# Low halves of two weight matrices on VectorE in whole pieces, state decay from the copied last column, and another order of work at the mixing

**Profiler page.** The page is one execution under the profiler, slowest core; times in us unless marked ns, Lnnn a source line. Parts: engine busy times, 40 slices in busy tenths (PEclk is TensorE's granted clock), DMA queues, the critical chain, the costliest instruction groups (busy, mean ns, idle before and its releaser), DMA issues. The chain is left out here.

```text
span 718.4 us, 13214 instructions
## 1 busy us (share of the span) xinstructions
PE 696.8 (97%) x5537; PEld 667.5 (93%) x5537; DVE 410.3 (57%) x726; ACT 238.8 (33%) x432; POOL 121.9 (17%) x138
## 2 busy tenths in 40 slices
PE   8986999999999999999999999899999999999997
PEld 8976889999999999999999999899989999998996
DVE  6998755646745656656625322286563656556244
ACT  4564722423422424423403313064124104313310
POOL 2224831000011000011100302134022103203000
PEclk9999999999999999999999999999999999999999
DMA  7893111211211212110002200160030021001001
GB/s 207 252 288 90 54 56 54 88 54 54 87 55 54 88 54 87 54 55 28 35 2 78 82 29 34 51 246 1 20 113 1 1 75 58 1 23 45 2 0 67
DMA packets 28300, 48.84 MB, mean 68 GB/s; under 512 B 3024, under 2 KB 14288, under 8 KB 28240
## 3 DMA queue, kind: packets, MB, share of 16 engines
q1 hardware_dynamic: 25040, 43.27, 19.6%
q10 hardware_dynamic: 3200, 4.72, 1.9%
HBM read 38.54 MB, written 9.44 MB: 67 GB/s over the span
## 5 line engine op out<-in xcount | busy, mean ns | idle before, releaser
L47 PE MATMUL ps_m<-uT_h,w_h 128*128 128x384 f32 x288 | 98.5, 342 | 2.1 <-DVE hid_l L522 2.1
L47 PE MATMUL ps_m<-hid_h,w_h 128*128 128x384 f32 x288 | 98.4, 342 | 0.0
L49 PE MATMUL ps_m<-uT_h,w_l 128*128 128x384 f32 x288 | 96.9, 337 | 0.0
L48 PE MATMUL ps_m<-uT_l,w_h 128*128 128x384 f32 x288 | 96.8, 336 | 0.0
L49 PE MATMUL ps_m<-hid_h,w_l 128*128 128x384 f32 x288 | 96.4, 335 | 0.0
L48 PE MATMUL ps_m<-hid_l,w_h 128*128 128x384 f32 x288 | 96.2, 334 | 0.0
L522 DVE SCALAR_TENSOR_TENSOR hid_l<-ps_m,hid_h 128x384 fp32r<-128x384 f32 x96 | 52.1, 555 | 65.4 <-ACT hid_h L41 65.4
L41 ACT ACTIVATE hid_h<-ps_m 128x384 fp32r<-128x384 f32 x96 | 46.9, 490 | 106.6 <-PE ps_m L49 106.2
L292 POOL TENSOR_TENSOR fade<-minus_blocks,fkq 112x384 f32<-112x384 f32 x20 | 26.8, 1340 | 232.1 <-DVE fkq L561 232.1
L47 PE MATMUL psum<-w_sgT_h,vn_h 128*128 128x384 f32 x192 | 64.1, 334 | 0.0
L48 PE MATMUL psum<-w_sgT_l,vn_h 128*128 128x384 f32 x192 | 64.1, 334 | 0.0
(11 more groups left out here) (156 smaller groups left out, 1466.5 us busy)
## 6 DMA issues: line engine op xcount, KB each, us to landing
fkq<-fkq_dram SPq DMA_DIRECT2D x72, 224.0 KB, 2.8
v<-v_rows_dram SPq DMA_DIRECT2D x24, 256.0 KB, 3.6
w_raw<-moe_w_ch_dram SPq DMA_DIRECT2D x8, 576.0 KB, 6.3
x_dram<-stage ACTq DMA_DIRECT2D x8, 576.0 KB, 3.0
out_dram<-o_sb SPq DMA_DIRECT2D x24, 192.0 KB, 1.9
x_a<-x_dram SPq DMA_DIRECT2D x2, 1152.0 KB, 5.6
w_sgT_raw<-moe_w_sgT_dram SPq DMA_DIRECT2D x6, 384.0 KB, 5.2
x_b<-x_dram SPq DMA_DIRECT2D x2, 1152.0 KB, 8.1
```

The costliest lines, as they stand in the source:

```text
L47: nc.tensor.matmul(out, lh, rh, start=start, stop=False)
L48: nc.tensor.matmul(out, lh, rl, start=False, stop=False)
L49: return nc.tensor.matmul(out, ll, rh, start=False, stop=stop)
```

**Timings so far.**

| what | value |
| --- | --- |
| time, median of 3 runs | 722.68 us (721.9 to 723.0) |
| the profiled execution | 721.16 us, span 718.4 us |
| TensorE (PE) busy | 696.8 us, 97% |
| VectorE (DVE) busy | 410.3 us, 57% |
| ScalarE (ACT) busy | 238.8 us, 33% |
| GpSimd (POOL) busy | 121.9 us, 17% |

**Reference program.**

```python
f = 1.0 / (1.0 + np.exp(-f_logit))          # (4, 8, 768, 48)
for t in range(S):
    state = f[:, :, t, :, None] * state + np.einsum('bhd,bhe->bhde', k[:, :, t], v[:, :, t])
    y[:, :, t] = np.einsum('bhd,bhde->bhe', q[:, :, t], state)
x = y as (4, 768, 384)
# first MLP
h = xt @ U @ V                               # xt = x transposed, U (768, 32), V (32, 768)
u = x + h.transpose(0, 2, 1)
x = u + np.maximum(u @ w_ch1, 0.0) @ w_ch2   # w_ch1 (384, 1536), w_ch2 (1536, 384)
# second MLP
h = gelu(x @ w_in); u, v = halves of h
v_s = einsum('ts,bsd->btd', w_sg, layer_norm(v) * g_ln) + b_sg[None, :, None]
out = x + (u * v_s) @ w_out
```

**Patch.** VectorE computes the low half of each of the eight weight pieces in one operation of 1,152 columns, set between its other work; the GpSimd operations for them are gone. `fade` and its matrix are gone: the state is multiplied by the last decay column that GpSimd copies into `ends`. GpSimd makes the low halves of U and V one chunk later, V in two parts, each after a grow_k. At c = 0 the order on VectorE and ScalarE is another: mix comes ahead of grow_k and of exp, and the mask goes behind the additions as before; in other phases grow_k and mask move between the evacuations of hidden tiles.

The diff, without declarations and index helpers:

```diff
@@ -213,7 +206,6 @@
             def load_f(n):
                 if n >= RING:
                     sp.wait_ge(qd_done, n - RING + 1)
-                    sp.wait_ge(fade_done, states_after(n - RING))
                     sp.wait_ge(ends_done, n - RING + 1)
                 sp.dma_start(fkq[:, n % RING, 0, :, :], fkq_in[n // NC, n % NC, :, 0, :, :]).then_inc(f_in[n % RING], 16)
 
@@ -282,15 +274,8 @@
                                         base=0, pattern=[[1, P]], channel_multiplier=-1)\
                     .then_inc(const_ready, 1)
 
-            def fade_of(n):
+            def ends_of(n):
                 pool.wait_ge(decay_done, n + 1)
-                last = fkq[:, n % RING, 0, :, P - 1:P]
-                if n % NC < NC - 1:
-                    unless_first(pool, state_done, states_after(n - 2) if n >= 2 else 0)
-                    if n == 0:
-                        pool.wait_ge(blocks_zero, 3)
-                    nc.gpsimd.tensor_tensor(fade[:, n % 2, :, :], spread(minus_blocks[:, :], 1, HP),
-                                            last.to_broadcast([ROWS, HP, 2 * D]), ALU.mult).then_inc(fade_done, 1)
                 nc.gpsimd.tensor_copy(ends[:, n, :], fkq[:, n % RING, 0, :, P - 1]).then_inc(ends_done, 1)
 
             def lo_of_U():
@@ -298,39 +283,24 @@
                 hi, lo = U_parts[:, :, :, 0, :], U_parts[:, :, :, 1, :]
                 nc.gpsimd.tensor_tensor(lo, U_raw_parts[:, :, :, 1, :], hi.bitcast(F32), ALU.subtract).then_inc(w_lo, 1)
 
-            def lo_of_V():
+            def lo_of_V(half):
                 pool.wait_ge(w_hi, 2)
-                nc.gpsimd.tensor_tensor(Vs[1][:, :], V_raws[1][:, :], Vs[0][:, :].bitcast(F32),
+                cols = slice(half * NT, (half + 1) * NT)
+                nc.gpsimd.tensor_tensor(Vs[1][:, cols], V_raws[1][:, cols], Vs[0][:, cols].bitcast(F32),
                                         ALU.subtract).then_inc(w_lo, 1)
-
-            def lo_of_w1(i):
-                pool.wait_ge(w_hi, 3 + i)
-                for c in range(CT):
-                    raw, hi, lo = [w1_piece(w, i)[:, c, :] for w in (w1_raw, w1_h, w1_l)]
-                    nc.gpsimd.tensor_tensor(lo, raw, hi.bitcast(F32), ALU.subtract).then_inc(w_lo, 1)
-
-            def lo_of_w2(i):
-                pool.wait_ge(w_hi, 7 + i)
-                for c in range(CT):
-                    raw, hi, lo = [w2_piece(w, i)[:, c, :] for w in (w2_raw, w2_h, w2_l)]
-                    nc.gpsimd.tensor_tensor(lo, raw, hi.bitcast(F32), ALU.subtract).then_inc(w_lo, 1)
 
             constants()
             for n in range(CHUNKS):
-                fade_of(n)
+                ends_of(n)
                 if n == 3:
+                    pool.wait_ge(kd_done, 5)
                     lo_of_U()
                 if n == 4:
-                    lo_of_V()
-                if n == NC:
-                    lo_of_w1(0)
-                    pool.wait_ge(filled, G_MIX + 1)
-                    lo_of_w1(1)
-                    lo_of_w1(2)
-                if n == NC + 1:
-                    lo_of_w1(3)
-                    for i in range(4):
-                        lo_of_w2(i)
+                    pool.wait_ge(kd_done, 6)
+                    lo_of_V(0)
+                if n == 5:
+                    pool.wait_ge(kd_done, 7)
+                    lo_of_V(1)
             later["lo_of_weights"](pool)
             later["lo_of_x2"](pool)
 
@@ -425,8 +395,6 @@
                         hi_of_V()
                     if n == 4:
                         hi_of_w1(0)
-                    if n == 5:
-                        hi_of_w1(1)
                 keep_xT(NC - 1)
 
             def weights_between(c, i):
@@ -450,9 +418,9 @@
                 before, behind = share(c)
                 if c == 0 or attending:
                     hi_of_x(n - 1)
-                if attending and n + 2 < CHUNKS:
-                    exp(n + 2)
                 if c == 0:
+                    if a == 1:
+                        hi_of_w1(1)
                     evacuate(b, MIX)
                     if attending:
                         seed(n + 1)
@@ -460,6 +428,9 @@
                         evacuate(b, item)
                         if attending and i == CT - 1:
                             rows_of_kd(n)
+                if attending and n + 2 < CHUNKS:
+                    exp(n + 2)
+                if c == 0:
                     if b:
                         store_x2(b - 1, 1)
                 for i, item in enumerate(before):
@@ -494,10 +465,6 @@
         @block.vector
         def _(dve):
             def constants():
-                nc.vector.memset(minus_blocks[:, :], 0.0).then_inc(blocks_zero, 1)
-                dve.wait_ge(blocks_zero, 1)
-                nc.vector.memset(minus_blocks[0:D, 0:D], -1.0).then_inc(blocks_zero, 1)
-                nc.vector.memset(minus_blocks[64:ROWS, D:2 * D], -1.0).then_inc(blocks_zero, 1)
                 nc.vector.memset(ps_yu[0:ROWS, 1, 0:C], 0.0).then_inc(sums_zero, 1)
                 nc.vector.memset(cap[:, :], 2.0 / DECAY_MIN).then_inc(const_ready, 1)
 
@@ -578,17 +545,25 @@
                 new = ps_yu[0:ROWS, 1, 0:C].rearrange("p (j e) -> p j e", e=2 * D)
                 old = state[:, :, :]
                 dve.wait_ge(y_done, n + 1)
-                dve.wait_ge(fade_done, states_after(n))
+                dve.wait_ge(ends_done, n + 1)
                 if n % NC:
                     nc.vector.tensor_tensor(old, new, old, ALU.add).then_inc(state_added, 1)
                     dve.wait_ge(state_added, sums_after(n))
                     new = old
-                nc.vector.tensor_tensor(old, new, fade[:, n % 2, :, :], ALU.mult).then_inc(state_done, 1)
+                last = ends[:, n, :].rearrange("p (j o) -> p j o", o=1).to_broadcast([ROWS, HP, 2 * D])
+                nc.vector.scalar_tensor_tensor(out=old, in0=new, scalar=-1.0, in1=last,
+                                               op0=ALU.mult, op1=ALU.mult).then_inc(state_done, 1)
 
             def lo_of_x(n):
                 dve.wait_ge(x_hi, n + 1)
                 nc.vector.tensor_tensor(xs[1][:, n % NC, :], y_bank(n)[:, 0:C], xs[0][:, n % NC, :].bitcast(F32),
                                         ALU.subtract).then_inc(x_lo, 1)
+
+            def lo_of_piece(i):
+                dve.wait_ge(w_hi, 3 + i)
+                raw, hi, lo = [(w1_piece if i < 4 else w2_piece)(w, i % 4)
+                               for w in ((w1_raw, w1_h, w1_l) if i < 4 else (w2_raw, w2_h, w2_l))]
+                nc.vector.tensor_tensor(lo, raw, hi.bitcast(F32), ALU.subtract).then_inc(piece_lo, 1)
 
             def largest_by_row():
                 dve.wait_ge(ends_done, CHUNKS)
@@ -615,6 +590,9 @@
                     update_state(n)
                     if n:
                         lo_of_x(n - 1)
+                lo_of_piece(0)
+
+            PIECES = {(0, 1): 2, (0, 4): 3, (0, 6): 4, (1, 1): 5, (1, 2): 6, (1, 3): 7}
 
             def mixed_parts(b):
                 for item in UTS[0:3]:
@@ -635,23 +613,33 @@
                     lo_of_x(n - 1)
                 if goes_on:
                     scan(n + 1)
-                    grow_k(n + 1)
                 if c == 0:
                     evacuate(b, MIX)
+                    if goes_on:
+                        grow_k(n + 1)
                     mixed_parts(b)
-                if attending:
-                    mask(n)
-                if c == 0:
+                    if attending:
+                        mask(n)
+                    if a == 1:
+                        lo_of_piece(1)
                     for item in UTS[3:6]:
                         evacuate(b, item)
-                for item in before:
+                for i, item in enumerate(before):
                     evacuate(b, item)
+                    if c and goes_on and i == 0:
+                        grow_k(n + 1)
+                    if c and attending and i == 1:
+                        mask(n)
+                    if a == 1 and (c, i) in PIECES:
+                        lo_of_piece(PIECES[c, i])
                 if goes_on:
                     decay_q(n + 1)
                 for i, item in enumerate(behind):
                     evacuate(b, item)
                     if attending and i == 0:
                         update_state(n)
+                    if a == 1 and (c, len(before) + i) in PIECES:
+                        lo_of_piece(PIECES[c, len(before) + i])
                 if (a, c) == (B, 1):
                     largest_by_row()
                 if (a, c) == (B, 2):
@@ -701,8 +689,8 @@
                         i = item[2]
                         if c == 0:
                             pe.wait_ge(*emptied(b, group(item) - 4))
-                        if b == 0 and c == 0:
-                            pe.wait_ge(w_lo, w1_lo(i // 3))
+                        if b == 0:
+                            pe.wait_ge(piece_lo, 1)
```

(13 more changed lines are left out.)

**Predicted.** TensorE, busy in 97% of the span, was taken as the bound, so time could come only from its waits or slower running. The terms 2 + 5 + 3.5 - 2 + 1.5 = 10 us gave 712.5 us, range 709.5 to 717.

**Outcome.** Run time went down by 1.7%.

The kernel after the change takes 710.83 us (median of 4 runs, 708.4 to 711.01); before, in the same rounds, 722.65 us (721.9 to 723.0). The ratio is 0.9827, with a 95% interval of 0.9805 to 0.9848: 11.8 us faster.

The account below looks back on a forecast made before the run.

Parts of the forecast that it names:

- The first six chunks: Lone chunks before the mixing, paced by VectorE: without fade and low halves of weights on GpSimd, about 2 us off.
- The first mixing: TensorE's idle stretch nearly closes as 4.3 us of scans and 0.7 of grow_k leave from ahead of mix: about 5 us.
- The gap at 88 to 92 us: TensorE busy 1.89 us, then clock 0.71, since GpSimd works on w_ch2 until 93.9; pieces on VectorE come earlier: about 3.5 us.
- stalls by the eight pieces on VectorE: Eight pieces put some 10 us on VectorE within 35 us; hidden tiles, masks, second piece sometimes late: 2 us taken back.
- The later mixings: Mixings of later entries have shorter waits; moving grow_k (0.69 us) should free about 1.5 us in all.

**Why the prediction was right in its sum, and which of its steps were not.**

The main cause: low halves computed on GpSimd read SBUF while VectorE had operations with two SBUF inputs to do, and held these up (four scans took 5.65 us instead of 1.36); TensorE then waited for VectorE's results, 4.88 us at the first mixing and 2.11 us in the second phase, and ran at a lower clock behind each wait. With only the low halves of w_ch1 and w_ch2 put back on GpSimd the kernel took 719.73 us, 8.9 us of the gain of 11.8. With GpSimd subtractions that nobody waits for it took 715.94 us, and with GpSimd fills of nearly the same busy time, which only write, 710.16 us. So 5.1 us come from reading beside VectorE alone, not from the amount of work on GpSimd and not from late data. For the rest of the 8.9 us the traces speak: with the low halves on GpSimd one scan of 0.39 us took 8.79 us, TensorE waited 5.35 us for the evacuation behind it, and it waited for no low half of a weight. The Trainium skill, in "SBUF — State Buffer", section "Who interferes with whom", has the same rule: a VectorE instruction with two SBUF inputs contends with a GpSimd instruction that reads SBUF, and not with one that only writes. The traces agree: four scans took 5.65 us beside reads and 1.36 us beside fills.

Point by point, by the two traces, which differ by 13.3 us in span:

- The first six chunks, which run alone ahead of the first mixing, were forecast to gain 2 us from the missing fade and the missing low halves. They gained 2.2 us (2.00 + 0.24). But fade by itself cost nothing: put back alone, it left 709.14 us and chunks of 7.15 us. The low halves of U and V, which still run on GpSimd, had held up two state multiplications (1.27 and 2.08 us instead of 0.56), since fade ran ahead of them. With U and V at their old places and no fade, 0.9 us came back. The other 1.3 us appear only in the kernel before, where fade runs ahead of them too.
- The first mixing was forecast at 5 us, from 4.3 us of scans and 0.7 us of grow_k; that the clock would stay high was said, but nothing was put down for it. By TensorE's own products the stretch gained 6.1 us. The wait accounts for 4.8, and its reason held. The clock accounts for the other 1.4: from the first product with V to the first hidden product TensorE needed 4.07 us at a clock granted at 0.57 from 63 to 67 us, and needs 2.71 at full speed. This term was missing.
- The gap at 88 to 92 us was forecast at 3.5 us, because GpSimd finishes the low halves of w_ch2 only at 93.9 us. It gained 3.8 us, but the reason was wrong, so the size was luck. TensorE waited 2.11 us for an evacuation by VectorE, and the first product with w_ch2 starts only at 96.70, after the low halves were done. VectorE was late because four scans and a grow_k took 5.3 us instead of 2.05, beside GpSimd's subtractions. The wait was worth 2.1 us and the lower clock behind it 1.6: TensorE started its next products 0.32 us apart instead of 0.17.
- Two us were taken back for stalls by the eight pieces on VectorE. That did not happen: TensorE is busy without a gap from 58 to 98 us, and the 10.8 us of pieces fell into time in which VectorE had been idle or held.
- The later mixings were forecast at 1.5 us. The second and third gained 0.7 us each, 1.4 in all. With the order of before put back the kernel took 713.83 us (711.28 to 720.65), 3.0 us more; about 1.1 us of the loss in its trace come from a high half of a weight piece that ScalarE then had to do ahead of `mix`, so the order, the first mixing included, is worth some 2 us.

The measured terms add up to 2.2 + 6.1 + 3.8 + 1.4 = 13.5 us, near the 13.3 of the traces. The forecast of 10 fell short by the 2 us of stalls that did not come, and by the 1.1 us by which the first mixing was put too low. The median moved less, by 11.8 us, because the profiled execution was the shortest of the four (708.4 us; the others took 710.8 to 711.0). A profile at 711.1 us, that of the run with fills, needs 362.9 us from VectorE's last decay operation of the attention to the end instead of 361.4, with TensorE's clock granted at 0.83 in the 10 us that hold most of its 2.2 us wait at the start of the second MLP, where the profile of 708.4 us shows 1.00. The profiles of all eight kernels (before, after and the six experiments) fall into these two groups, four at 361.4 and four at 362.9 to 363.0 us, whatever was changed. The other runs of the kernel after the change were not profiled; that they have the longer stretch is likely but not shown.

In the traces, counted from the fourth chunk to the last, the low halves of w_ch1 and w_ch2 put back cost 9.0 us and the order put back 3.1; with the 2.2 us of the first six chunks that is 14.3 us, against 13.5 for all of it. Without the 1.1 us of the high half it is 13.2.

**What to carry to other kernels.**

When a VectorE operation of known length is now and then two to twenty times as long, look at what GpSimd reads at that moment: that time counts as busy and hides in the mean of the group. Work on GpSimd that "costs nothing", being off the chain of waits, can cost more than the same work on VectorE, if VectorE has gaps; if it must stay on GpSimd, put it beside VectorE operations with one input in PSUM. And ask of each wait what the engine named was doing just before: here TensorE's wait for an evacuation was a wait for scans that were themselves held.

**What the runs showed of the hardware.**

A held VectorE operation can miss its turn between two GpSimd operations that follow each other at once. With the low halves back on GpSimd one scan of 0.39 us stood for 8.79 us while GpSimd ran subtractions of about 0.97 us back to back, and ended 0.28 us behind the last. But it need not. In the kernel before, the same two kinds of operation did both. At the first mixing one scan took 4.01 us, until GpSimd's row of six was done. In the second phase the engines took turns, each scan 1.17 us and a subtraction started every 1.1 us, VectorE first and then GpSimd:

```profile
57.55 4.01 DVE L546 TENSOR_TENSOR_SCAN growth<-fkq,cap 112x128 f32<-112x128 f32 x1
...
84.51 1.17 DVE L546 TENSOR_TENSOR_SCAN growth<-fkq,cap 112x128 f32<-112x128 f32 x1
85.60 1.17 DVE L546 TENSOR_TENSOR_SCAN growth<-fkq,cap 112x128 f32<-112x128 f32 x1
```

```profile
84.24 1.16 POOL L316 TENSOR_TENSOR w_l<-w_raw,w_h 128x384 fp32r<-128x384 f32 x1
85.36 1.14 POOL L316 TENSOR_TENSOR w_l<-w_raw,w_h 128x384 fp32r<-128x384 f32 x1
```

The idle subtractions mostly took turns, too: 15 of them took 18.63 us instead of 14.54. What decides between the two stays open. So the cost of a hold-up has no bound that one GpSimd operation would give.

The hold-up works the other way too. After the change GpSimd's copy of four columns, which took 0.18 us behind fade, takes 0.71 us when it starts beside a VectorE operation with two SBUF inputs, and ends with it:

```profile
37.60 0.71 POOL L279 COPY ends<-fkq 112x4 f32<-112x4 f32 x1 [1.43 <-DVE fkq L528]
...
42.30 1.01 POOL L289 TENSOR_TENSOR V_l<-V_raw_l,V_h 128x384 fp32r<-128x384 f32 x1 [3.99 <-DVE fkq L520]
```

```profile
37.57 0.69 DVE L532 SCALAR_TENSOR_TENSOR fkq<-fkq 112x512 f32<-112x512 f32 x1
...
42.14 1.22 DVE L540 TENSOR_TENSOR scores<-ps_sc,causal 128x1024 f32<-128x1024 f32 x1
```

The second row of each pair is the favourable case: the mask has one input in PSUM and takes its usual 1.22 us beside a GpSimd subtraction of 1.01 us.
